# Host layouts of q, k and v for the loads of an attention stage

## The chip, the cores and the metric

The program runs on one core of a Trainium2 chip. The metric is the device time of one execution in microseconds; the time of a kernel is the median over its runs. A time read inside an execution counts from its first instruction and comes from one profiled execution.

## The reference

Three stages follow one another, all in float32:

```
scores = q @ k^T / sqrt(64)               # 2 batches, 8 heads, 768 positions, 64 columns
keep   = (column < 4) | (0 <= row - column < 128)        # 4 sink columns and a window
a      = softmax(where(keep, scores, -1e9));   x = a @ v  # 1536 tokens x 512
x      = x + gate * (relu(x @ w1[e]) @ w2[e])  for tokens with x @ w_skip > 0,
         e = argmax(x @ w_gate)           # 8 experts, 512 -> 1024 -> 512
h      = x @ w_in                         # 512 -> 2048
out    = ((a0 + a1 h + a2 h^2 + a3 h^3) / (1 + |b0||h| + |b1| h^2 + 1e-6)) @ w_out
```

The host may lay arrays out anew (transpose, repeat, pad) before the launch; it does no arithmetic.

## The kernel before

The program is a row of blocks, one behind the other: attention, routing, experts, and the last stage. The engines of a block start when the block before it has ended. The change touches only attention and the host's layouts.

Attention works in four groups: two batches times two halves of the heads, four heads each (G = 4, `GROUPS` = 4). A group has six steps, one for each tile of 128 query rows (`z.QT` = 6); a step j scores its tile against two tiles of keys, takes the softmax, transposes the probabilities and weighs v. The steps form a pipeline: in its turn j TensorE runs `fill(j)` (some matmuls without use, for four values of j), the transposes of step j - 2, the scores of step j, the sink scores of step j + 1, and the weighing of v of step j - 3 (lines 326 to 333). Every engine runs its instructions in the order written, and waits are counts of semaphores.

To keep float32 exactness, q and k are split into a high and a low part in a shorter form. The partitions hold 64 columns of a head twice: k appears in both halves, and in q's tile one half is made the low part. So q and k are loaded twice, into partitions 0 to 63 and 64 to 127 (lines 156 to 162). They arrive by thirds of the sequence (256 positions, `THIRDS` = 3) into `k_raw` and `q_raw`, one buffer each for all groups. The first third of group 0 is split by VectorE (lines 411 to 418); later thirds get k's high part from VectorE (`high_k`, line 466) or ScalarE (`high_k_act`), q's high part from ScalarE (`high_q`), and both low parts from GpSimd (lines 224 to 236). The load of the next group's third waits until the low part of the same third has been taken (`k_low_ready`, `q_low_ready`).

All of attention's loads are issued by SyncE, in this order for each group: k and q of third 0, of third 1, of third 2, then v (lines 148 to 173). v goes to `v_sb` (six tiles of 128 rows, four heads, 66 columns of which 64 are v's) with one DMA a head, in runs of 64 floats. Its first four rows go to `v_sink` once more, a block of four partitions for each head, also one DMA a head; the rest of `v_sink` is zero from a memset of GpSimd. v waits for these memsets in group 0 (`zeroed`, `sink_ones`), and from group 2 on for the steps that still read the buffer. The k load of the next group stands behind v in SyncE's order.

VectorE's order matters too. In its turn j it runs the softmax of step j - 1, places the sink columns of step j, normalises step j - 4, and, in every second turn, casts a k third of the next group (line 483), for which it waits for the load. The cast of the first k third of group 1 stands in turn 2, ahead of the softmax of step 2:

```python
            for j in range(STEPS + 1 + LAG_O):
                if 0 <= j - 1 < STEPS:
                    softmax(j - 1)
                if j < STEPS and place(j)[1] >= 2:
                    place_sinks(j)
                ...
                    if i % 2 == 1 and n + 1 < GROUPS:
                        high_k((n + 1) * THIRDS + i // 2)
```

Of the kernel before, what the change touches and what calls it, by code (L numbers as in the profile page):

```python
# [5 lines left out]
ALU = mybir.AluOpType  # L6
ACT = mybir.ActivationFunctionType
AX_X = mybir.AxisListType.X
F32 = mybir.dt.float32
# [4 lines left out]
P = 128  # L14
# [7 lines left out]
class Shapes:  # L22


    def __init__(self, q, w1, w_in):
        self.B, self.H, self.DH, self.S = q.shape
        assert 2 * self.DH == P
# [12 lines left out]
        self.EXPERT_TILES = self.N // P  # L40

        self.NOWHERE = 2 ** 11
        assert self.N <= self.NOWHERE


def attention(nc, z, keep, q, k, v, w_route, rows_dram, mixed_dram, n_sink, window):

    G = z.H // 2
    GC = G * z.DH
# [5 lines left out]
    THIRDS = 3  # L55
    THIRD = z.S // THIRDS
# [6 lines left out]
    with ExitStack() as ctx:  # L63
        sb = lambda name, shape, dt=F32: ctx.enter_context(nc.sbuf_tensor(name, shape, dt))
        ps = lambda name, shape, dt=F32: ctx.enter_context(nc.psum_tensor(name, shape, dt))
        sem = lambda name: ctx.enter_context(nc.semaphore(name))

        raw = [sb(f"{n}_raw", [P, G, z.S]) for n in "kq"]

        q_first = keep.early[:].rearrange("p c d -> p (c d)")[:, 0:G * z.S].rearrange("p (h s) -> p h s", h=G)  # L70
        q_split = [q_first, sb("q_split1", [P, G, z.S], F32R)[:]]
        k_split = [keep.work[:, g * 2 * G * z.S:(g + 1) * 2 * G * z.S].rearrange("p (w h s) -> p w h s", w=2, h=G) for g in range(2)]
        k_sink = [sb(f"k_sink{g}", [P, G, 2, n_sink], F32R) for g in range(2)]
        v_sb = [sb(f"v_sb{g}", [P, z.QT, G, VW]) for g in range(2)]
        v_sink = [sb(f"v_sink{g}", [G * n_sink, G, VW]) for g in range(2)]
# [58 lines left out]
        def third(p):  # L134

            return slice(p * THIRD, (p + 1) * THIRD)
# [8 lines left out]
        @block.sync  # L145
        def _(sp):

            for n in range(GROUPS):
                b, g = n // 2, n % 2
                heads = slice(g * G, (g + 1) * G)  # L150
                for p in range(THIRDS):
                    count, c = n * THIRDS + p, third(p)
                    if n > 0:

                        sp.wait_ge(k_low_ready, count - THIRDS + 1)
                    for part in (slice(0, z.DH), slice(z.DH, P)):
                        sp.dma_start(raw[0][part, :, c], k[b, heads, :, c].rearrange("h d s -> d h s")).then_inc(k_loaded[p], 16)
                    if n > 0:

                        sp.wait_ge(q_low_ready, count - THIRDS + 1)  # L160
                    for part in (slice(0, z.DH), slice(z.DH, P)):
                        sp.dma_start(raw[1][part, :, c], q[b, heads, :, c].rearrange("h d s -> d h s")).then_inc(q_loaded[p], 16)

                if n == 0:
                    sp.wait_ge(zeroed, 7)
                    sp.wait_ge(sink_ones, 4)
                if n >= 2:

                    sp.wait_ge(normed, (n - 1) * z.QT)
                for h in range(G):  # L170
                    c = g * GC + h * z.DH
                    sp.dma_start(v_sb[g][:, :, h, 0:z.DH], v[b, :, c:c + z.DH].rearrange("(i p) c -> p i c", p=P)).then_inc(v_loaded[g], 16)
                    sp.dma_start(v_sink[g][h * n_sink:(h + 1) * n_sink, h, 0:z.DH], v[b, 0:n_sink, c:c + z.DH]).then_inc(v_loaded[g], 16)

            sp.dma_start(keep.w_route[:, :, 0:z.E + 1], w_route.rearrange("(k p) c -> p k c", p=P)).then_inc(keep.w_route_loaded, 16)

            for b in range(z.B):
                sp.wait_ge(normed, 2 * (b + 1) * z.QT)
                for rows in (rows_dram, mixed_dram):
                    sp.dma_start(rows[b * z.S:(b + 1) * z.S, :].rearrange("(t p) d -> p t d", p=P),  # L180
                                 keep.x_tok[:, b * z.QT:(b + 1) * z.QT, :]).then_inc(keep.rows_stored, 16)

        @block.gpsimd
        def _(pool):
# [39 lines left out]
            for count in range(1, GROUPS * THIRDS):  # L224
                n, p = divmod(count, THIRDS)
                g, c = n % 2, third(p)
                q_hi = q_split[g][z.DH:, :, c]

                pool.wait_ge(k_high_ready, count + 1)
                pool.wait_ge(k_low_ready, count)  # L230
                pool.wait_ge(q_low_ready, count)
                pool.tensor_tensor(k_split[g][:, 1, :, c], raw[0][:, :, c], k_split[g][:, 0, :, c].bitcast(F32), ALU.subtract).then_inc(k_low_ready, 1)  # L232

                pool.wait_ge(q_high_ready, count + 1)
                pool.wait_ge(k_low_ready, count + 1)
                pool.tensor_tensor(q_hi, raw[1][z.DH:, :, c], q_hi.bitcast(F32), ALU.subtract).then_inc(q_low_ready, 1)

        @block.tensor
        def _(pe):
# [96 lines left out]
        def _(act):  # L336

            def high_k_act(p):

                act.wait_ge(k_loaded[p], 32)  # L340
                act.activation(k_split[0][:, 0, :, third(p)], raw[0][:, :, third(p)], ACT.Copy).then_inc(k_high_ready, 1)

            def high_q(count):

                n, p = divmod(count, THIRDS)
                act.wait_ge(q_loaded[p], (n + 1) * 32)
                if count > 0:
                    act.wait_ge(q_high_ready, count)
                act.activation(q_split[n % 2][:, :, third(p)], raw[1][:, :, third(p)], ACT.Copy).then_inc(q_high_ready, 1)

            def sink_keys(n):

# [55 lines left out]
        def _(dve):  # L408

            c = third(0)  # L410
            dve.wait_ge(q_loaded[0], 32)
            nc.vector.tensor_copy(q_split[0][:, :, c], raw[1][:, :, c]).then_inc(q_high_ready, 1)
            dve.wait_ge(k_high_ready, 1)
            nc.vector.tensor_tensor(k_split[0][:, 1, :, c], raw[0][:, :, c], k_split[0][:, 0, :, c].bitcast(F32),
                                    ALU.subtract).then_inc(k_low_ready, 1)
            dve.wait_ge(q_high_ready, 1)
            q_hi = q_split[0][z.DH:, :, c]
            nc.vector.tensor_tensor(q_hi, raw[1][z.DH:, :, c], q_hi.bitcast(F32), ALU.subtract).then_inc(q_low_ready, 1)
            dve.wait_ge(masks_ready, 4)

            def softmax(j):
# [44 lines left out]
            def high_k(count):  # L466

                n, p = divmod(count, THIRDS)
                dve.wait_ge(k_loaded[p], (n + 1) * 32)
                dve.wait_ge(k_high_ready, count)  # L470
                nc.vector.tensor_copy(k_split[n % 2][:, 0, :, third(p)], raw[0][:, :, third(p)]).then_inc(k_high_ready, 1)  # L471

            for j in range(STEPS + 1 + LAG_O):
                if 0 <= j - 1 < STEPS:
# [982 lines left out]
            rounds(body)  # L1457


def program(nc, q, k, v, w_route, w1, w2, w_in, w_out, coef, out, n_sink, window):  # L1460
    z = Shapes(q, w1, w_in)
    keep = Kept()
    rows_dram = nc.dram_tensor("rows_dram", [z.N, z.D], F32).ap()
    mixed_dram = nc.dram_tensor("mixed_dram", [z.N, z.D], F32).ap()
    with ExitStack() as ctx:
# [13 lines left out]
        with ExitStack() as stages:  # L1479
# [12 lines left out]
            attention(nc, z, keep, q, k, v, w_route, rows_dram, mixed_dram, n_sink, window)  # L1492
# [31 lines left out]
```

## Time and profile before

| what | value |
| --- | --- |
| time, median of 3 runs | 589.51 us (588.82 to 591.97) |
| profiled execution, its span from first to last instruction | 588.9 us (the profile has no other time for it) |
| instructions | 9184 |
| TensorE busy | 553.5 us (94%) |
| VectorE, ScalarE, GpSimd busy | 67%, 54%, 47% |
| mean granted TensorE clock | 0.965 |
| moved by DMA | 74.56 MB, 127 GB/s on the mean |
| SyncE issues: k, q | 24 each, 256 KB |
| SyncE issues: v_sb, v_sink | 16 of 192 KB, 16 of 1 KB |

The names in the profile: PE is TensorE's matmul and PEld its weight load, DVE is VectorE, ACT ScalarE, POOL GpSimd, SPq the queue of SyncE that issues DMAs. L157 is line 157 of the kernel. An arrow reads "written from": `work<-k_raw` writes the tile `work` (the split k lies there) from `k_raw`. "x8" is the number of instructions merged in a row of the order of time; [2.35 <-DVE probs L452] is the idle time ahead of it and the instruction that ended it. In such a row a pair of instructions with one time beside it lasts that time together.

### The profile page before, as it was taken

Reading aid. Unit: us, or ns where it says so; the run is one execution under the profiler, and the core shown is the slowest. Engines: PE = TensorE matmul, PEld = TensorE weight load, DVE = VectorE, ACT = ScalarE, POOL = GpSimd, SP = SyncE. Lnnn points to the kernel's source line nnn. Section 1 sums busy time; section 2 is a strip of 40 time slices with the busy share of each in tenths; the row PEclk is TensorE's granted clock in tenths of the full one; section 3 lists DMA queues with packets and bytes.
Section 4 is the critical chain, followed back from the end, with each engine's and each line's share of the span. In section 5 each row is a group of like instructions: output and inputs, shape, how many; then the busy total and the mean of one; then the engine's idle time right before and its main releaser. Section 6 shows DMA issues by size and latency. Waiting matters only on the chain. (4 is left out here: it accounts for less than half of the span.)

```text
span 588.9 us, 9184 instructions
## 1 busy us (share of the span) xinstructions
PE 553.5 (94%) x3200; PEld 483.0 (82%) x3201; DVE 395.9 (67%) x426; ACT 315.6 (54%) x557; POOL 277.0 (47%) x233
## 2 busy tenths in 40 slices
PE   6799999998869999999957999999999999999997
PEld 6799999987759999999956888888888888888885
DVE  3466877730732626576605999888898888888884
ACT  3576767643301435454506876665665655755653
POOL 5745546000021122100004999966667667667663
PEclk9888999998868999999979999999999999999999
DMA  9994655008924848999431221000200000100001
GB/s 202 231 234 114 169 126 217 3 0 319 416 86 122 320 179 325 392 390 383 169 110 46 71 72 53 37 18 2 89 19 0 1 1 2 71 1 0 1 1 72
DMA packets 50856, 74.56 MB, mean 127 GB/s; under 512 B 16111, under 2 KB 28399, under 8 KB 50816
## 3 DMA queue, kind: packets, MB, share of 16 engines
q1 hardware_dynamic: 47648, 65.06, 34.6%
q10 hardware_dynamic: 1728, 5.24, 2.8%
q0 software_dynamic: 1440, 3.73, 1.9%
q8 instruction: 24, 0.39, 0.3%
q14 instruction: 16, 0.13, 0.1%
HBM read 63.21 MB, written 11.80 MB: 127 GB/s over the span
## 5 line engine op out<-in xcount | busy, mean ns | idle before, releaser
L1444 DVE RECIPROCAL den<-den 128x512 f32<-128x512 f32 x48 | 160.9, 3353 | 33.6 <-POOL den L1250 33.6
L1301 PE MATMUL moe_h_ps<-x_hi,work 128*128 128x512 f32 x384 | 95.7, 391 | 3.3 <-DVE g L1449 2.7
L1250 POOL TENSOR_TENSOR den<-den,side 128x512 f32<-128x512 f32 x48 | 62.2, 1296 | 77.5 <-ACT den L1374 77.5
L1301 PEld LDWEIGHTS moe_h_ps<-x_hi,work 128*128 128x128 f32 x384 | 72.0, 188 | 20.0 <-DVE g L1449 3.2
L915 PEld LDWEIGHTS h_ps<-x_tok,w_sb 128*128 128x128 f32 x576 | 68.2, 198 | 2.3 <-issue 1.7
L915 PE MATMUL h_ps<-x_tok,w_sb 128*128 128x128 f32 x576 | 68.4, 281 | 1.4 <-ACT x_tok L942 1.4
L1243 POOL TENSOR_TENSOR g_lo<-g,g_hi 128x512 fp32r<-128x512 f32 x48 | 62.1, 1295 | 3.3 <-ACT g_hi L1396 3.3
L1252 POOL TENSOR_TENSOR g<-g,square 128x512 f32<-128x512 f32 x48 | 62.0, 1293 | 2.6 <-ACT g L1379 2.6
L1368 ACT ACTIVATE square<-moe_h_ps 128x512 f32<-128x512 f32 x48 | 28.7, 597 | 63.3 <-PE moe_h_ps L1301 63.3
L1320 PE MATMUL o_ps<-w_out_hi,g_hi 128*128 128x512 f32 x144 | 57.6, 400 | 0.4 <-ACT g_hi L1396 0.4
L1321 PE MATMUL o_ps<-w_out_lo,g_hi 128*128 128x512 f32 x144 | 57.0, 396 | 0.0
L768 DVE TENSOR_TENSOR w_lo<-w_raw,w_hi 128x1024 fp32r<-128x1024 f32 x32 | 37.9, 1221 | 23.6 <-ACT w_hi L759 23.6
L1301 PE MATMUL moe_h_ps<-x_lo,work 128*128 128x512 f32 x192 | 51.4, 390 | 0.0
L322 PEld LDWEIGHTS out_ps<-v_sb,probsT 128*128 128x128 f32 x352 | 42.0, 195 | 5.5 <-issue 4.8
L322 PE MATMUL out_ps<-v_sb,probsT 128*128 128x66 f32 x352 | 45.1, 281 | 0.0
L1396 ACT ACTIVATE g_hi<-g 128x512 fp32r<-128x512 f32 x48 | 30.5, 636 | 26.2 <-DVE g L1449 18.9
L232 POOL TENSOR_TENSOR work<-k_raw,work 128x1024 fp32r<-128x1024 f32 x11 | 26.0, 2362 | 37.6 <-DVE work L471 32.4
L1301 PEld LDWEIGHTS moe_h_ps<-x_lo,work 128*128 128x128 f32 x192 | 36.0, 188 | 7.5
L738 POOL DMA_INDIRECT xs<-rows_dram,slot_token x9 | 9.4, 1049 | 68.7 <-DVE x_tok L1020 53.2
L1314 PE MATMUL o_ps<-w_out_hi,g_lo 128*128 128x512 f32 x144 | 41.1, 397 | 0.6 <-POOL g_lo L1243 0.6
L759 ACT ACTIVATE w_hi<-w_raw 128x1024 fp32r<-128x1024 f32 x32 | 31.5, 1046 | 18.3 <-PE y_ps L928 14.6
L370 ACT ACTIVATE probsT<-probsT_ps 128x512 f32<-128x512 f32 (+1 forms) x48 | 24.6, 560 | 30.5 <-PE probsT_ps L302 30.4
(176 smaller groups left out, 1060.2 us busy)
## 6 DMA issues: line engine op xcount, KB each, us to landing
w_raw<-in_w SPq DMA_DIRECT2D x32, 512.0 KB, 7.4
w_sb<-in_w SPq DMA_DIRECT2D x8, 2048.0 KB
k_raw<-in_k SPq DMA_DIRECT2D x24, 256.0 KB, 4.7
q_raw<-in_q SPq DMA_DIRECT2D x24, 256.0 KB, 5.4
x_tok<-in_w_in ACTq DMA_DIRECT2D x8, 512.0 KB, 6.1
v_sb<-in_v SPq DMA_DIRECT2D x16, 192.0 KB
rows_dram<-x_tok SPq DMA_DIRECT2D x2, 1536.0 KB, 6.8
mixed_dram<-x_tok SPq DMA_DIRECT2D x2, 1536.0 KB, 10.8
```

The lines of the kernel that those rows point to most:

```text
L322: mm = pe.matmul(sums_ps[:, h, :], probsT[j % 2][:, h, side, :], v_sb[g][:, i - 1 + side, h, :], start=i < 2 and side == (1 if i == 0 else ...
L759: nc.scalar.activation(keep.w2_hi[:, f, :], keep.w2_raw[:, f, :], ACT.Copy).then_inc(keep.w2_hi_ready, 1)
L768: nc.vector.tensor_tensor(keep.w2_lo[:, f, :], keep.w2_raw[:, f, :], keep.w2_hi[:, f, :].bitcast(F32), ALU.subtract).then_inc(keep.w2_lo_r ...
L915: mm = pe.matmul(h_ps[:, f, :], w1_sb[par][:, k, f * P:(f + 1) * P], xT[:, k, :], start=k == 0, stop=k == z.KD - 1)
L1243: pool.tensor_tensor(g_lo[c % 2][:], g[c % DEEP][:], g_hi[c % 2][:].bitcast(F32), ALU.subtract).then_inc(g_lo_ready, 1)
L1250: pool.tensor_tensor(den[d][:], den[d][:], side[c % 2][:], ALU.add).then_inc(den_ready, 1)
L1252: pool.tensor_tensor(g[d][:], g[d][:], square[c % 2][:], ALU.mult).then_inc(num2_ready, 1)
L1301: mm = pe.matmul(h_ps[bank % HB][:], w[:, k, f], x[:, k, :], start=n == 0 and k == 0, stop=n == len(parts) - 1 and k == z.KD - 1)
L1314: return pe.matmul(o_ps[i][:], g_lo[c % 2][:, tok(i)], w_high(c), start=False, stop=c == C - 1)
L1320: pe.matmul(o_ps[i][:], g_hi[c % 2][:, tok(i)], w_high(c), start=c == 0, stop=False)
L1321: pe.matmul(o_ps[i][:], g_hi[c % 2][:, tok(i)], w_low(c), start=False, stop=False)
L1444: nc.vector.reciprocal(den[d][:], den[d][:]).then_inc(inv_ready, 1)
```

## The change

The host now lays q and k out as [batch, half of the heads, third, 128, head, position in the third]: the 64 columns twice, one below the other, and for each partition a run of 4 heads times 256 positions, 4 KB. `k_raw` and `q_raw` get the shape [128, third, head, position]. A third of k or q is one DMA over 128 partitions instead of two over 64. v is laid out as [batch, half, 128, tile, head, column] and loaded with one DMA for a group; its runs in `v_sb` stay 64 floats, since the tile has two columns more. The first rows of v come as an array of their own with the zeros in it, 16 partitions by four heads by 64 columns, in one DMA. The semaphores count 16 for a third instead of 32, and 32 for v in a group instead of 32 a head. The engines read the raw tiles as `raw[0][:, p]` in place of `raw[0][:, :, c]`.

```diff
-        raw = [sb(f"{n}_raw", [P, G, z.S]) for n in "kq"]
+        raw = [sb(f"{n}_raw", [P, THIRDS, G, THIRD]) for n in "kq"]
...
                 for p in range(THIRDS):
-                    count, c = n * THIRDS + p, third(p)
+                    count = n * THIRDS + p
                     if n > 0:
                         sp.wait_ge(k_low_ready, count - THIRDS + 1)
-                    for part in (slice(0, z.DH), slice(z.DH, P)):
-                        sp.dma_start(raw[0][part, :, c], k[b, heads, :, c].rearrange("h d s -> d h s")).then_inc(k_loaded[p], 16)
+                    sp.dma_start(raw[0][:, p], k[b, g, p]).then_inc(k_loaded[p], 16)
                     if n > 0:
                         sp.wait_ge(q_low_ready, count - THIRDS + 1)
-                    for part in (slice(0, z.DH), slice(z.DH, P)):
-                        sp.dma_start(raw[1][part, :, c], q[b, heads, :, c].rearrange("h d s -> d h s")).then_inc(q_loaded[p], 16)
+                    sp.dma_start(raw[1][:, p], q[b, g, p]).then_inc(q_loaded[p], 16)
...
-                for h in range(G):
-                    c = g * GC + h * z.DH
-                    sp.dma_start(v_sb[g][:, :, h, 0:z.DH], v[b, :, c:c + z.DH].rearrange("(i p) c -> p i c", p=P)).then_inc(v_loaded[g], 16)
-                    sp.dma_start(v_sink[g][h * n_sink:(h + 1) * n_sink, h, 0:z.DH], v[b, 0:n_sink, c:c + z.DH]).then_inc(v_loaded[g], 16)
+                sp.dma_start(v_sb[g][:, :, :, 0:z.DH], v[b, g]).then_inc(v_loaded[g], 16)
+                sp.dma_start(v_sink[g][:, :, 0:z.DH], v_first[b, g]).then_inc(v_loaded[g], 16)
...
-                pool.tensor_tensor(k_split[g][:, 1, :, c], raw[0][:, :, c], k_split[g][:, 0, :, c].bitcast(F32), ALU.subtract).then_inc(k_low_ready, 1)
+                pool.tensor_tensor(k_split[g][:, 1, :, c], raw[0][:, p], k_split[g][:, 0, :, c].bitcast(F32), ALU.subtract).then_inc(k_low_ready, 1)
...
-                    pe.wait_ge(v_loaded[g], 32 * G * (b + 1))
+                    pe.wait_ge(v_loaded[g], 32 * (b + 1))
...
-                dve.wait_ge(k_loaded[p], (n + 1) * 32)
+                dve.wait_ge(k_loaded[p], (n + 1) * 16)
...
-    turned = lambda a: np.ascontiguousarray(a.transpose(0, 1, 3, 2))
+    G = H // 2
+    third = S // 3
+
+    def turned(a):
+        a = a.reshape(B, 2, G, 3, third, D).transpose(0, 1, 3, 5, 2, 4)
+        return np.ascontiguousarray(np.concatenate([a, a], axis=3))
+
+    def first_rows(a):
+        rows = np.zeros((B, 2, G, n_sink, G, D), a.dtype)
+        for h in range(G):
+            rows[:, :, h, :, h] = a.reshape(B, 2, G, S, D)[:, :, h, :n_sink]
+        return rows.reshape(B, 2, G * n_sink, G, D)
+
     arrays = {
-        "q": turned(q), "k": turned(k), "v": np.ascontiguousarray(v.transpose(0, 2, 1, 3)).reshape(B, S, H * D),
+        "q": turned(q), "k": turned(k),
+        "v": np.ascontiguousarray(v.reshape(B, 2, G, S // 128, 128, D).transpose(0, 1, 4, 3, 2, 5)),
+        "v_first": first_rows(v),
```

The other places change in the same manner: the remaining waits and readers of the raw tiles, the shapes, and the new argument `v_first` handed down.

## Rows read from the trace of the kernel before

**Rows 1.** The page's slices: busy tenths of the DMA engines in 40 slices of 14.7 us.

```profile
...
DMA  9994655008924848999431221000200000100001
...
```

**Rows 2.** Waits from 0 to 140 us: engine, line, releaser, us in total, times, longest.

```profile
...
DVE early L412 <- DMA q_raw<-in_q: 7.8, 1, 7.8
...
DVE work L471 <- DMA k_raw<-in_k: 6.9, 1, 6.9
...
ACT q_split L349 <- DMA q_raw<-in_q: 3.3, 1, 3.3
...
```

**Rows 3.** Stretches: PE, PEld, DVE, ACT, POOL busy us; TensorE clock, DMA share, GB/s.

```profile
...
2.00:4.00 2.00, 1.93 (x9) 1.93 (x10) 0.00 (x0) 0.08 (x1) 2.00 (x6) 1.00 0.81 208
...
30.00:32.00 2.00, 1.98 (x11) 1.86 (x10) 1.46 (x5) 0.54 (x2) 0.14 (x1) 0.50 1.11 238
...
3.00:15.00 12.00, 9.04 (x62) 8.67 (x60) 5.61 (x7) 4.46 (x8) 6.70 (x18) 1.00 1.10 246
15.50:19.00 3.50, 2.71 (x16) 2.74 (x17) 0.87 (x2) 1.61 (x2) 3.19 (x3) 0.73 1.39 215
...
136.00:140.00 4.00, 3.66 (x18) 3.48 (x17) 0.00 (x0) 1.42 (x3) 0.00 (x0) 0.57 1.05 393
...
148.50:156.00 7.50, 5.70 (x49) 5.28 (x47) 5.27 (x11) 4.48 (x8) 0.00 (x0) 1.00 1.03 424
...
```

**Rows 4.** SyncE's DMA issues in order of time: start us, us held, line, tile.

```profile
...
0.80 1.39 SPq L157 DMA_DIRECT2D k_raw<-in_k  x2
...
8.89 0.54 SPq L172 DMA_DIRECT2D v_sb<-in_v  x1
9.47 1.59 SPq L173 DMA_DIRECT2D v_sink<-in_v  x1
...
16.76 0.45 SPq L173 DMA_DIRECT2D v_sink<-in_v  x1
17.25 1.26 SPq L157 DMA_DIRECT2D k_raw<-in_k  x2
...
133.75 0.36 SPq L180 DMA_DIRECT2D rows_dram<-x_tok  x1
...
```

**Rows 5.** Engines in order of time, 0 to 28 us: start us, us, instructions, [idle before].

```profile
...
2.07 7.89 PE L493 MATMUL out_ps<-ident 128*128 128x128 f32 x48 [2.07 <-POOL ident L188]
...
5.52 0.52 POOL L219 MEMSET w_route_sb<- 128x512 f32 x1
...
7.95 0.70 DVE L412 CAST early<-q_raw 128x1024 fp32r<-128x1024 f32 x1 [7.81 <-DMA q_raw<-in_q]
...
9.81 1.22 DVE L418 TENSOR_TENSOR early<-q_raw,early 64x1024 fp32r<-64x1024 f32 x1
...
13.80 2.35 POOL L236 TENSOR_TENSOR early<-q_raw,early 64x1024 fp32r<-64x1024 f32 x1
...
16.29 0.58 PE L284 MATMUL out_ps<-k_sink,early 128*128 128x8 f32 x4 [3.04 <-POOL early L236]
...
20.59 1.20 PE L267 MATMUL scores_ps<-work,early 128*128 128x256 f32 x8
...
23.79 1.21 PE L267 MATMUL scores_ps<-work,early 128*128 128x256 f32 x8
23.95 0.70 DVE L471 CAST work<-k_raw 128x1024 fp32r<-128x1024 f32 x1 [6.85 <-DMA k_raw<-in_k]
24.56 1.22 DVE L429 SCALAR_TENSOR_TENSOR probs<-scores_ps,mask 128x1024 f32<-128x1024 f32 x1
...
27.35 0.98 PE L284 MATMUL out_ps<-k_sink,early 128*128 128x8 f32 x4 [2.35 <-DVE probs L452]
...
```

**Rows 6.** TensorE in order of time, 30 to 41 us, columns as before.

```profile
...
30.34 1.91 PE L302 MATMUL probsT_ps<-ident,probs 128*128 128x128 f32 x8
...
36.24 1.04 PE L302 MATMUL probsT_ps<-ident,probs 128*128 128x128 f32 x8
...
40.74 1.04 PE L302 MATMUL probsT_ps<-ident,probs 128*128 128x128 f32 x8
...
```

More of the change, by code:

```diff
@@ L25, in __init__ @@
     def __init__(self, q, w1, w_in):
-        self.B, self.H, self.DH, self.S = q.shape
-        assert 2 * self.DH == P
+        self.B, halves, thirds, twice, group, third = q.shape
+        self.H, self.DH, self.S = halves * group, twice // 2, thirds * third
+        assert twice == P
         self.D = self.H * self.DH
@@ L43, in __init__, with attention @@
         assert self.N <= self.NOWHERE
-def attention(nc, z, keep, q, k, v, w_route, rows_dram, mixed_dram, n_sink, window):
+def attention(nc, z, keep, q, k, v, v_first, w_route, rows_dram, mixed_dram, n_sink, window):
     G = z.H // 2
@@ L149, in _ @@
                 b, g = n // 2, n % 2
-                heads = slice(g * G, (g + 1) * G)
                 for p in range(THIRDS):
-                    count, c = n * THIRDS + p, third(p)
+                    count = n * THIRDS + p
                     if n > 0:
                         sp.wait_ge(k_low_ready, count - THIRDS + 1)
-                    for part in (slice(0, z.DH), slice(z.DH, P)):
-                        sp.dma_start(raw[0][part, :, c], k[b, heads, :, c].rearrange("h d s -> d h s")).then_inc(k_loaded[p], 16)
+                    sp.dma_start(raw[0][:, p], k[b, g, p]).then_inc(k_loaded[p], 16)
                     if n > 0:
                         sp.wait_ge(q_low_ready, count - THIRDS + 1)
-                    for part in (slice(0, z.DH), slice(z.DH, P)):
-                        sp.dma_start(raw[1][part, :, c], q[b, heads, :, c].rearrange("h d s -> d h s")).then_inc(q_loaded[p], 16)
+                    sp.dma_start(raw[1][:, p], q[b, g, p]).then_inc(q_loaded[p], 16)
                 if n == 0:
@@ L231, in _ @@
                 pool.wait_ge(q_low_ready, count)
-                pool.tensor_tensor(k_split[g][:, 1, :, c], raw[0][:, :, c], k_split[g][:, 0, :, c].bitcast(F32), ALU.subtract).then_inc(k_low_ready, 1)
+                pool.tensor_tensor(k_split[g][:, 1, :, c], raw[0][:, p], k_split[g][:, 0, :, c].bitcast(F32), ALU.subtract).then_inc(k_low_ready, 1)
                 pool.wait_ge(q_high_ready, count + 1)
                 pool.wait_ge(k_low_ready, count + 1)
-                pool.tensor_tensor(q_hi, raw[1][z.DH:, :, c], q_hi.bitcast(F32), ALU.subtract).then_inc(q_low_ready, 1)
+                pool.tensor_tensor(q_hi, raw[1][z.DH:, p], q_hi.bitcast(F32), ALU.subtract).then_inc(q_low_ready, 1)
         @block.tensor
@@ L338, in high_k_act @@
             def high_k_act(p):
-                act.wait_ge(k_loaded[p], 32)
-                act.activation(k_split[0][:, 0, :, third(p)], raw[0][:, :, third(p)], ACT.Copy).then_inc(k_high_ready, 1)
+                act.wait_ge(k_loaded[p], 16)
+                act.activation(k_split[0][:, 0, :, third(p)], raw[0][:, p], ACT.Copy).then_inc(k_high_ready, 1)
             def high_q(count):
                 n, p = divmod(count, THIRDS)
-                act.wait_ge(q_loaded[p], (n + 1) * 32)
+                act.wait_ge(q_loaded[p], (n + 1) * 16)
                 if count > 0:
                     act.wait_ge(q_high_ready, count)
-                act.activation(q_split[n % 2][:, :, third(p)], raw[1][:, :, third(p)], ACT.Copy).then_inc(q_high_ready, 1)
+                act.activation(q_split[n % 2][:, :, third(p)], raw[1][:, p], ACT.Copy).then_inc(q_high_ready, 1)
             def sink_keys(n):
@@ L410, in _ @@
             c = third(0)
-            dve.wait_ge(q_loaded[0], 32)
-            nc.vector.tensor_copy(q_split[0][:, :, c], raw[1][:, :, c]).then_inc(q_high_ready, 1)
+            dve.wait_ge(q_loaded[0], 16)
+            nc.vector.tensor_copy(q_split[0][:, :, c], raw[1][:, 0]).then_inc(q_high_ready, 1)
             dve.wait_ge(k_high_ready, 1)
-            nc.vector.tensor_tensor(k_split[0][:, 1, :, c], raw[0][:, :, c], k_split[0][:, 0, :, c].bitcast(F32),
+            nc.vector.tensor_tensor(k_split[0][:, 1, :, c], raw[0][:, 0], k_split[0][:, 0, :, c].bitcast(F32),
                                     ALU.subtract).then_inc(k_low_ready, 1)
@@ L417, in _ @@
             q_hi = q_split[0][z.DH:, :, c]
-            nc.vector.tensor_tensor(q_hi, raw[1][z.DH:, :, c], q_hi.bitcast(F32), ALU.subtract).then_inc(q_low_ready, 1)
+            nc.vector.tensor_tensor(q_hi, raw[1][z.DH:, 0], q_hi.bitcast(F32), ALU.subtract).then_inc(q_low_ready, 1)
             dve.wait_ge(masks_ready, 4)
@@ L468, in high_k @@
                 n, p = divmod(count, THIRDS)
-                dve.wait_ge(k_loaded[p], (n + 1) * 32)
+                dve.wait_ge(k_loaded[p], (n + 1) * 16)
                 dve.wait_ge(k_high_ready, count)
-                nc.vector.tensor_copy(k_split[n % 2][:, 0, :, third(p)], raw[0][:, :, third(p)]).then_inc(k_high_ready, 1)
+                nc.vector.tensor_copy(k_split[n % 2][:, 0, :, third(p)], raw[0][:, p]).then_inc(k_high_ready, 1)
             for j in range(STEPS + 1 + LAG_O):
@@ L1457, in _, with program @@
             rounds(body)
-def program(nc, q, k, v, w_route, w1, w2, w_in, w_out, coef, out, n_sink, window):
+def program(nc, q, k, v, v_first, w_route, w1, w2, w_in, w_out, coef, out, n_sink, window):
     z = Shapes(q, w1, w_in)
@@ L1491, in program @@
             keep.rows_stored = ctx.enter_context(nc.semaphore("own_rows_stored"))
-            attention(nc, z, keep, q, k, v, w_route, rows_dram, mixed_dram, n_sink, window)
+            attention(nc, z, keep, q, k, v, v_first, w_route, rows_dram, mixed_dram, n_sink, window)
             keep.w1_sb = [own(f"w1_sb{i}", [P, z.KD, z.F]) for i in range(2)]
```

## The prediction

> **What bounds the kernel now.** I read the page's slices first. The DMA engines are at nine tenths in the first three slices of 14.7 us [rows 1], which is the first third of attention, and much lower in the next slices of attention. So the change, which touches only attention's loads, can matter at the start; whether it does is a question of who waits for a load. The table of waits for the stretch of attention answers it [rows 2]: VectorE waited 7.8 us for the first q third and 6.9 us, once, for a k third; ScalarE waited 3.3 us for a q third. After that no engine waits for a load again, although the loads of groups 2 and 3 are still to come: what follows is paced by TensorE at about 4.5 us a step (36.24 to 40.74) [rows 6]. Attention ends as a block at 133.75 us, where SyncE stores its last rows [rows 4]; routing, experts and the last stage begin only behind it, so I count what attention gains at its start as a gain of the whole.
>
> The two waits, in order of time. The first q third comes at 7.95 us; VectorE splits q and k until 11.03, GpSimd then subtracts for the second third until 16.15, TensorE scores the sinks of step 2 at 16.29, runs its fill and comes to the scores of step 2 at 20.59 and of step 3 at 23.79 [rows 5]. The second: VectorE, in order, stands at the cast of the first k third of group 1 until 23.95 (L471); behind it queue the softmax of step 2 (24.56) and the sink columns of step 3, and for these TensorE idles 2.35 us before 27.35 [rows 5]. After this idleness TensorE runs at half its clock: 0.50 at 30 to 32 us [rows 3], which is 1.2 instead of 2.4 GHz.
>
> Why is that k third so late? Its DMA is issued at 17.25 us, behind the v loads, which SyncE issues from 8.89 to 17.21 us: an issue of v_sink takes 1.59 us when the queue is full and 0.45 us when it isn't [rows 4]. And it lies behind 12 DMAs of 256 KB for k and q and 768 KB of v.
>
> **The change part by part.**
>
> *k and q in one DMA of 128 partitions, runs of 4 KB.* Same bytes: 3.15 MB for group 0, 524 KB a third. Their rate today is 246 GB/s at a full queue (3 to 15 us) [rows 3]. The trace has no load of exactly this form early on; the nearest rows are loads over 128 partitions, which moved 393 GB/s in DMAs of 512 KB with 2 KB runs (136 to 140 us) and 424 GB/s with 4 KB runs (148.5 to 156 us) [rows 3]. Bounds: 246 (nothing won) to 424; I take 408, between the two rows of 128 partitions, since only half a row's form differs.
> First bytes: 208 GB/s from 2 to 4 us [rows 3] are 416 KB by 4.0 us; at 246 GB/s they began at 2.31. q's first third (1.05 MB in all) was moved at 4.0 + 0.632/0.246 = 6.57 and used at 7.95, so completion takes about 1.35 us. At 408 GB/s it is moved at 2.31 + 2.57 = 4.88 and usable at 6.23: 1.7 us earlier (1.6 by 393, 1.8 by 424, 0 by 246). The chain VectorE, GpSimd, TensorE up to 16.29 follows it, since its other inputs (k's and q's second third, by 7.5 and 8.8 us) come earlier too. One thing caps the move: the keep-warm matmuls end at 9.96 us (2.07 + 7.89) [rows 5], so the first scores gain 1.2 us, not 1.7; they aren't last on the way to 16.29, so I cost that at nothing. **First term: -1.7 us.**
>
> The Trainium skill speaks against the size of this (DMA: Bandwidth & Descriptors, Rules for kernel authors and the measured table of its Bandwidth section): it wants at least 1 MiB in a DMA for full bandwidth and gives 341 GB/s at 1 MB, and these DMAs hold 0.5 MiB. By 341 the first q third would be usable at 2.31 + 3.08 + 1.35 = 6.74, 1.2 us earlier instead of 1.7. The row of 136 to 140 us, 393 GB/s with DMAs of 512 KB one behind the other, doesn't agree, and I keep 1.7.
>
> *Issues.* Twelve issues for k and q become six, eight for v become two in each group. A k issue takes about 0.7 us [rows 4]; even at that price six are out by 5 us, and v can go at about 6.1 us, when GpSimd's last memset that it waits for is done (5.52 + 0.52) [rows 5], instead of 8.89. v is still 256 B runs, 3072 of them, now in one DMA: its issue isn't in the trace. Lower bound one v issue as it is, 0.54 us; upper bound SyncE is held until all of v has moved. v moves at 215 GB/s (15.5 to 19 us) [rows 3]: k and q done at 2.31 + 3.15/0.408 = 10.0, v (0.80 MB with its first rows, which now carry zeros, 16 KB instead of 4) at 13.75. With the free SyncE the k third of group 1 is moved by 15.0 and usable at 16.4; with the held one it is issued at 13.8, starts 1.5 us later (as 0.80 to 2.31), and is usable at 13.8 + 1.5 + 1.3 + 1.35 = 17.95. I take the upper bound, because SyncE was held like this before.
>
> *What is late next.* VectorE needs scores of step 2 for the next softmax: 20.59 + 1.20 - 1.7 = 20.1. The cast takes 0.68, so the k third has to be there by 19.4; there are 1.5 us to spare even with the held SyncE, and the wait goes from VectorE's path altogether. From that softmax to the sink scores that TensorE waited for is 27.35 - 24.56 = 2.8 us: 22.9. TensorE itself is only through the scores of step 3 at 23.79 + 1.21 - 1.7 = 23.3. So its own order is last, the 2.35 us idleness is gone in full (bounds 0 to 2.35), and 27.35 becomes 23.3. **Second term: -2.35 us.**
>
> *The clock.* Half clock came behind this idleness. The step from 30.34 to 36.24 took 5.90 us against 4.50 for the next; its eight transposes 1.91 against 1.04 [rows 6]. Without the idle stretch I expect the full clock: 1.4 us for that step, and of the 3.0 us from 27.35 to 30.34, also slow, I take 0.6, a fifth, since I can't tell how much of it other engines set. Bounds: 0 (the clock drops all the same) to 3.3 (half of the 6.7 slow us to 34). **Third term: -2.0 us.**
>
> *At nothing.* The new tile order of k and q (the operands are read as one run of 1024 instead of four of 256) is hidden in nothing but also removes no elements; loads of groups 1 to 3 lie beside TensorE's steps, none was waited for; v lands at about 15 us and is first used after 23.3. v for group 1 goes out behind the thirds of group 1, and its first use lies six steps of 4.5 us behind that of group 0.
>
> **Sum:** -1.7 - 2.35 - 2.0 = -6.05 us. The page gives the profiled execution by its span, 588.9 us, 0.6 below the median 589.5 of the runs: 582.9 by the span, 583.4 by the median.
>
> **The rivals.**
>
> *The clock drops anyway (584.9 to 585.4).* TensorE still idles before the sink scores of step 2 (3.04 us before 16.29 [rows 5]), and other stretches may now fall into half clock. Then only -4.05 holds, and some 0.5 of the third term: 585. For it: the clock follows TensorE's history, which the change shifts. Against: behind 14.6 us I find no TensorE idleness over half a microsecond any more.
>
> *The rate doesn't rise (588.1).* If the DMA engines get the new loads in 1 KB runs after all (four heads, each 256 long, not merged into one run), or the 246 GB/s isn't a matter of run and partitions, the first q third stays at 7.95; only v's issues no longer delay the k third. k and q are moved at 2.31 + 3.15/0.246 = 15.1, v at 18.8, the k third at 20.95, usable at 22.3, the softmax after the cast at 23.1 instead of 24.56: -1.45 and the idleness, so the slow clock, stays. Against: the loads of 128 partitions at 393 and more. The Trainium skill (DMA: Bandwidth & Descriptors, Rules for kernel authors) says that two transfers to the two halves of the partitions share the same 16 engines, so that joining them adds no engine; by that the gain hangs on the run length alone, and no row of 1 KB runs over 128 partitions tells.
>
> *v's single DMA is the new wait (592.5).* 3072 small runs in one DMA might run on a part of the engines. On a quarter of them v would move at 215/4 = 54 GB/s, 14.9 us, until 24.9; the k third behind it is usable at 24.9 + 1.3 + 1.35 = 27.5 in place of 23.95, VectorE stands 3.6 us longer than now, the slow clock stays too: +3, after what the start gives back, 592 to 593. It decides from the point where v takes over 10 us (80 GB/s). Against: today's v loads have the same runs and 128 partitions and move 215.
>
> **How the numbers follow.** Forecast (all three terms, 581 to 584.4): 0.60. Clock drops anyway: 0.18. Rate doesn't rise: 0.14. v's DMA: 0.05. The rest, 0.03, is unplaced and goes to the slower half. Half a per cent, 2.9 us, is about what can be told from no change: faster is below 586.6 and holds the first two cases and little of the third, 0.79; same 0.14; slower 0.07. The range goes from 580.8 (all bounds at their best: -1.8, -2.35, -3.3, and 1 us of scatter in the runs) to 588.2, with the case of the unchanged rate inside; the forecast's own range is 581 to 584.4.
>
> **What would show it.** Right, if the changed profile has over 390 GB/s between 3 and 9 us; VectorE's first instruction near 6.2 us; no wait of VectorE for a k third over 1 us; TensorE without an idle stretch over 1 us after 15 us; and clock 1.00 from 23 to 32 us. The rate step is wrong if the first instruction stays near 7.9 us; the second if the cast at 16 to 18 us still waits until TensorE has its scores; the third if the clock is 0.50 in this stretch. If the start is 6 us ahead at 40 us but the attention doesn't end 6 us earlier, the count of a gain as a gain of the whole was wrong.

## The result

The changed kernel takes 582.22 us (median of 4 runs, 581.8 to 582.97) against 590.73 us of the kernel before on the same chip: ratio 0.985, 95% interval 0.9809 to 0.9892. The profiled execution has a span of 580.7 us against 588.9, 8.2 us less. The forecast was 583.4, with a range of 580.8 to 588.2, and a gain of 6.05 us. Runs of one kernel spread with the mean granted clock of TensorE: on the chips of the experiments nine runs of the kernel before took over 595 us at 0.950 to 0.957, and twenty took under 590 us at 0.961 to 0.971.

The waits of the stretch of attention (engine, line, releaser, us in total, times, longest) in the changed kernel. VectorE's two were 7.8 and 6.9 us before [rows 2]; ScalarE's wait of 3.3 us for a q third of group 1 is gone, and the last row is what it still waits for a q third of group 0:

```profile
DVE early L409 <- DMA q_raw<-in_q: 5.3, 1, 5.3
...
DVE work L468 <- DMA k_raw<-in_k: 1.5, 1, 1.5
...
ACT early L346 <- DMA q_raw<-in_q: 0.4, 1, 0.4
```

SyncE's issues (start, us held): v and its first rows stand at 6.04 and 6.76 us, and SyncE is held for 6.34 us at the second, so the k third of group 1 leaves at 13.15 instead of 17.25; attention's last rows are stored from 125.43 instead of 133.75 [rows 4]. The last row is the program's last store of the output.

```profile
6.04 0.68 SPq L169 DMA_DIRECT2D v_sb<-in_v  x1
6.76 6.34 SPq L170 DMA_DIRECT2D v_sink<-in_v_first  x1
13.15 0.58 SPq L157 DMA_DIRECT2D k_raw<-in_k  x1
...
125.43 0.36 SPq L177 DMA_DIRECT2D rows_dram<-x_tok  x1
...
577.50 1.02 SPq L1214 DMA_DIRECT2D out<-o_sb  x2
```

The same store in the kernel before:

```profile
585.68 1.03 SPq L1217 DMA_DIRECT2D out<-o_sb  x2
```

The engines in order of time (start, us, instructions, idle before). These rows answer to [rows 5, 6]:

```profile
5.42 1.15 DVE L409 CAST early<-q_raw 128x1024 fp32r<-128x1024 f32 x1 [5.27 <-DMA q_raw<-in_q]
5.50 0.51 POOL L216 MEMSET w_route_sb<- 128x512 f32 x1
...
14.45 0.58 PE L281 MATMUL out_ps<-k_sink,early 128*128 128x8 f32 x4 [3.06 <-POOL early L233]
...
16.72 0.69 DVE L468 CAST work<-k_raw 128x1024 fp32r<-128x1024 f32 x1 [1.46 <-DMA k_raw<-in_k]
...
19.94 1.23 DVE L426 SCALAR_TENSOR_TENSOR probs<-scores_ps,mask 128x1024 f32<-128x1024 f32 x1 [2.52 <-PE scores_ps L264]
...
21.87 1.19 PE L264 MATMUL scores_ps<-work,early 128*128 128x256 f32 x8
...
22.90 0.50 PE L281 MATMUL out_ps<-k_sink,early 128*128 128x8 f32 x4
...
24.90 1.03 PE L299 MATMUL probsT_ps<-ident,probs 128*128 128x128 f32 x8
...
29.03 1.04 PE L299 MATMUL probsT_ps<-ident,probs 128*128 128x128 f32 x8
```

The first q third comes at 5.42 instead of 7.95 us, the sink scores of step 2 at 14.45 instead of 16.29, those of step 4, for which TensorE had idled, at 22.90 instead of 27.35, the transposes of step 2 at 24.90 instead of 30.34, of step 3 at 29.03 instead of 36.24. VectorE still waits 1.46 us for the k third at 16.72, but its next softmax stands at 19.94 behind a wait of 2.52 us for scores, so this costs nothing.

Stretches (busy us of PE, PEld, DVE, ACT, POOL; TensorE clock, DMA share, GB/s). The half clock that stood at 30 to 32 us [rows 3] is now full, and one near 18 us is left:

```profile
0.00:2.00 2.00, 0.00 (x0) 0.01 (x1) 0.02 (x1) 1.22 (x2) 1.34 (x8) 1.00 0.12 20
2.00:4.00 2.00, 1.93 (x9) 1.93 (x10) 0.00 (x0) 0.08 (x1) 2.00 (x6) 1.00 0.95 354
4.00:6.00 2.00, 2.00 (x11) 2.00 (x11) 0.58 (x1) 1.06 (x1) 1.84 (x14) 1.00 0.92 317
...
12.00:14.00 2.00, 0.00 (x0) 0.00 (x0) 1.97 (x2) 2.00 (x5) 2.00 (x1) 1.00 1.15 194
...
18.00:20.00 2.00, 2.00 (x14) 2.00 (x12) 0.06 (x1) 1.96 (x6) 1.83 (x2) 0.59 1.02 406
...
30.00:32.00 2.00, 2.00 (x15) 1.52 (x13) 1.33 (x2) 2.00 (x6) 2.00 (x1) 1.00 0.70 221
...
56.00:58.00 2.00, 2.00 (x15) 1.52 (x13) 1.13 (x3) 1.92 (x5) 2.00 (x1) 1.00 1.03 414
```

So the gain is 4.45 us at 22.90, 7.21 at 29.03 and 8.32 at the end of attention. From there to the last stores of the output it is 452.1 us in the changed kernel (577.50 less 125.43) and 451.9 before (585.68 less 133.75): in this pair of profiles the gain of attention was a gain of the whole. That the two agree to 0.2 us is in part luck: over all twelve profiles this remainder takes 451.3 to 455.2 us, and 454.6 in a second profile of the changed kernel (`e9_changed_again`).

### The profile page after: what moved, and what is told of

Its sections match the earlier page's. It is cut to its first block and busy times, and to the rows that moved or that the text cites. A ratio compares the mean times of both kernels' runs of the same rounds, so it can differ in the third digit from the quotient of the medians.

```text
span 580.7 us, 9136 instructions
## 1 busy us (share of the span) xinstructions
PE 548.1 (94%) x3200; PEld 477.9 (82%) x3201; DVE 396.6 (68%) x426; ACT 315.5 (54%) x557; POOL 277.8 (48%) x233
## 5 line engine op out<-in xcount | busy, mean ns | idle before, releaser
L1298 PE MATMUL moe_h_ps<-x_hi,work 128*128 128x512 f32 x384 | 97.1, 395 | 3.9 <-DVE g L1446 2.7
L912 PEld LDWEIGHTS h_ps<-x_tok,w_sb 128*128 128x128 f32 x576 | 67.0, 195 | 2.3 <-issue 1.7
```

The source lines that it names most:

```text
L912: mm = pe.matmul(h_ps[:, f, :], w1_sb[par][:, k, f * P:(f + 1) * P], xT[:, k, :], start=k == 0, stop=k == z.KD - 1)
L1298: mm = pe.matmul(h_ps[bank % HB][:], w[:, k, f], x[:, k, :], start=n == 0 and k == 0, stop=n == len(parts) - 1 and k == z.KD - 1)
```

## The experiments

There were ten runs, in three groups; each was compared with runs of the kernel before on its own chip. Where a difference of a few us is at stake I read the profiles stage by stage, because the medians of the kernel before spread by some us from chip to chip.

**The four loads: run length or partitions?** The change did two things to k and q at once. Two kernels each do one.

`e3_128_1k`: one DMA over 128 partitions, but into the old tile, so in runs of 1 KB.

```diff
-        raw = [sb(f"{n}_raw", [P, THIRDS, G, THIRD]) for n in "kq"]
+        raw = [sb(f"{n}_raw", [P, G, z.S]) for n in "kq"]
...
-                    sp.dma_start(raw[0][:, p], k[b, g, p]).then_inc(k_loaded[p], 16)
+                    sp.dma_start(raw[0][:, :, third(p)], k[b, g, p]).then_inc(k_loaded[p], 16)
```

> One DMA over 128 partitions for a third of k or q, but in runs of 1 KB (four to a partition). Theory P (64 partitions held the rate at 246 GB/s): 340 GB/s or more between 3 and 9 us, VectorE's first instruction at 5.4 to 6.2 us, span 580.5 to 583. Theory R (the run length held it): 246 GB/s, first instruction near 7.5 us, span 586 to 589.

`e4_64_4k`: runs of 4 KB, but two DMAs of 64 partitions.

```diff
-                    sp.dma_start(raw[0][:, p], k[b, g, p]).then_inc(k_loaded[p], 16)
+                    for part in (slice(0, z.DH), slice(z.DH, P)):
+                        sp.dma_start(raw[0][part, p], k[b, g, p, part]).then_inc(k_loaded[p], 16)
```

> Runs of 4 KB, but two DMAs of 64 partitions for a third of k or q. Theory P (64 partitions held the rate): about 246 GB/s between 3 and 9 us, VectorE's first instruction near 7.5 us, span 586 to 589. Theory R (run length): 390 GB/s or more, first instruction at 5.4 to 6.2 us, span 580.5 to 583.

The stretch of 3 to 9 us, the last number GB/s, in the kernel before (64 partitions, 1 KB; its second row is used further down):

```profile
3.00:9.00 6.00, 6.00 (x39) 6.00 (x38) 1.05 (x2) 1.06 (x1) 3.12 (x16) 1.00 1.09 251
54.00:58.00 4.00, 4.00 (x24) 4.00 (x24) 1.37 (x6) 2.49 (x6) 2.67 (x2) 0.58 0.23 53
```

In `e4_64_4k` (64 partitions, 4 KB):

```profile
3.00:9.00 6.00, 6.00 (x45) 6.00 (x44) 1.22 (x2) 1.06 (x1) 3.10 (x16) 1.00 1.06 242
```

In `e3_128_1k` (128 partitions, 1 KB):

```profile
3.00:9.00 6.00, 6.00 (x44) 6.00 (x43) 2.32 (x3) 1.90 (x2) 3.10 (x16) 1.00 1.05 341
```

In the changed kernel (128 partitions, 4 KB):

```profile
3.00:9.00 6.00, 6.00 (x43) 6.00 (x42) 3.55 (x3) 1.77 (x2) 3.55 (x16) 1.00 0.96 350
54.00:58.00 4.00, 4.00 (x32) 3.46 (x31) 3.01 (x7) 3.77 (x9) 3.67 (x2) 1.00 0.97 357
```

251 and 242 GB/s with two DMAs over 64 partitions, 341 and 350 with one over 128: over this stretch the rate goes with the partitions and hardly with the run length. In the other profiles the halves moved 255 to 264 (1 KB) and one DMA over 128 partitions 352 to 397 (4 KB). Theory P holds on both sides, with one rival left open: with the partitions, the number and size of the DMAs changed too (two of 256 KB against one of 512 KB), and no run loads a third of k or q over 128 partitions in two DMAs. The first q third is in use at 7.79 us in `e4_64_4k` and at 6.65 in `e3_128_1k`:

```profile
7.79 0.69 DVE L411 CAST early<-q_raw 128x1024 fp32r<-128x1024 f32 x1 [7.64 <-DMA q_raw<-in_q]
```

```profile
6.65 0.69 DVE L409 CAST early<-q_raw 128x1024 fp32r<-128x1024 f32 x1 [6.51 <-DMA q_raw<-in_q]
```

So the length of the runs does have a part: 128 partitions with 4 KB are in use at 5.42 and with 1 KB at 6.65. The rate isn't the same at the start, where it counts. From 2 to 4 us `e3_128_1k` moves 230 GB/s:

```profile
2.00:4.00 2.00, 1.93 (x9) 1.93 (x10) 0.00 (x0) 0.08 (x1) 2.00 (x6) 1.00 0.71 230
```

The changed kernel moves 354 there. With 292 GB/s from 4 to 6 us, the first k and q thirds of `e3_128_1k` are moved at about 6.0 us by my estimate, against 4.95 in the changed kernel (worked out below). The longer issue, 0.68 us with 1 KB against 0.39 with 4 KB, may be part of it; I haven't split that off. For the end it mattered little: `e3_128_1k` took 583.33 us, ratio 0.9895 (0.9829 to 0.9961), its attention ends 0.65 us later than the changed kernel's. `e4_64_4k` took 592.26 us, ratio 1.0023 (0.9987 to 1.0058): no gain at all, although v was joined there too. My expectation of 340 or more was met; the first instruction, expected at 5.4 to 6.2, was later.

The Trainium skill has the reason that fits (SBUF — State Buffer, "Door 1: The DMA port swizzle"): partitions 0 to 63 are reached through 8 of the 16 DMA ports, for which it gives about 218 GB/s. The traces agree in kind: 242 and 251 GB/s, somewhat above, with the DMAs of both halves following one another in the queue. No run here shows a port itself.

**k and q, or v?** `e1_kq_only` leaves v as it was.

```diff
-                sp.dma_start(v_sb[g][:, :, :, 0:z.DH], v[b, g]).then_inc(v_loaded[g], 16)
-                sp.dma_start(v_sink[g][:, :, 0:z.DH], v_first[b, g]).then_inc(v_loaded[g], 16)
+                for h in range(G):
+                    c = g * GC + h * z.DH
+                    sp.dma_start(v_sb[g][:, :, h, 0:z.DH], v[b, :, c:c + z.DH].rearrange("(i p) c -> p i c", p=P)).then_inc(v_loaded[g], 16)
+                    sp.dma_start(v_sink[g][h * n_sink:(h + 1) * n_sink, h, 0:z.DH], v[b, 0:n_sink, c:c + z.DH]).then_inc(v_loaded[g], 16)
```

> k and q as in the changed kernel, v as before (eight DMAs a group). Theory A (the gain comes from the k and q loads over 128 partitions): span 580 to 582, some 8 us under the kernel before; VectorE's first instruction at 5.4 us as in the changed kernel (7.95 before); SyncE issues v from 6.0 us on and the k third of group 1 well before 13.15 us, VectorE doesn't wait for it over 1.5 us. Rival B (v's single DMA carries at least a third of the gain, by freeing SyncE): span 584 or more, the k third of group 1 issued later than 13.15 us and VectorE waiting over 3 us at its cast.

`e2_v_only` leaves k and q as they were, and joins v.

> v and its first rows in one DMA each, k and q as before. Theory A: first VectorE instruction stays at 7.9 us; SyncE is held behind v until about 18 us, so the k third of group 1 is issued no earlier than the 17.25 us of before; span 588 to 591, no gain. Rival B: the k third is usable by 21 us instead of 23.95 and the span falls to 586 or below.

The rows of `e1_kq_only` (first q third, issue of the k third of group 1, its cast), and of `e2_v_only` (the same, with the issue of v's first rows):

```profile
5.50 1.07 DVE L411 CAST early<-q_raw 128x1024 fp32r<-128x1024 f32 x1 [5.36 <-DMA q_raw<-in_q]
...
12.56 0.34 SPq L157 DMA_DIRECT2D k_raw<-in_k  x1
...
16.66 0.69 DVE L470 CAST work<-k_raw 128x1024 fp32r<-128x1024 f32 x1 [1.59 <-DMA k_raw<-in_k]
```

```profile
8.02 0.69 DVE L410 CAST early<-q_raw 128x1024 fp32r<-128x1024 f32 x1 [7.88 <-DMA q_raw<-in_q]
...
9.52 7.53 SPq L171 DMA_DIRECT2D v_sink<-in_v_first  x1
...
17.09 1.28 SPq L157 DMA_DIRECT2D k_raw<-in_k  x2
...
23.54 0.69 DVE L469 CAST work<-k_raw 128x1024 fp32r<-128x1024 f32 x1 [6.04 <-DMA k_raw<-in_k]
```

With k and q alone everything is there: 5.50 and 16.66 us against 5.42 and 16.72 of the changed kernel, attention ends at 125.26 (125.43), 583.37 us, ratio 0.9871 (0.9808 to 0.9934). The span of its profile, 583.0, is above the 580 to 582 that I expected, and that lies behind attention (454.5 us there). Eight v DMAs let the k third go at 12.56, no later than one does (13.15, and 12.21 in `e9_changed_again`). With v alone SyncE is held 7.53 us instead of stopping four times, the k third goes at 17.09 us (17.25 before) and is in use at 23.54 (23.95): no gain, 593.18 us, ratio 1.0034 (0.9996 to 1.0072). Theory A holds; joining v does nothing measurable here. As I read these rows, what holds SyncE is how fast v and what lies ahead of it moves, not how many issues carry it.

**Idleness and the clock.** `e5_cast_later` is the kernel before with the cast behind the softmax of step 2.

```diff
-                    if i % 2 == 1 and n + 1 < GROUPS:
+                    if i % 2 == 1 and n + 1 < GROUPS and j != 2:
                         high_k((n + 1) * THIRDS + i // 2)
+                    if j == 3:
+                        high_k(THIRDS)
```

> The kernel before with one move: VectorE's cast of the first k third of group 1 stands one turn later, behind the softmax of step 2; all loads as before. Theory A (terms two and three of the prediction: the cast's wait makes TensorE idle 2.35 us, and this idleness brings the half clock): the sink scores that stood at 27.35 us come at about 25.0, no half clock between 27 and 34 us, transposes of step 3 at 31.5 to 32.5 instead of 36.24, span 4 to 5.5 us under the kernel before. Rival C (the clock falls anyway, by the idleness ahead of 16.3 us): half clock between 27 and 34 us stays, span 2 to 2.5 us under. Rival D (another load is late in its place): TensorE idles as long elsewhere before 30 us, span within 1 us of before.

```profile
24.77 0.50 PE L284 MATMUL out_ps<-k_sink,early 128*128 128x8 f32 x4
...
25.52 1.06 ACT L349 ACTIVATE q_split<-q_raw 128x1024 fp32r<-128x1024 f32 x1 [2.68 <-DMA q_raw<-in_q]
...
29.53 0.27 PE L299 MATMUL sink_ps<-ident,sink_probs 128*16 128x128 f32 x1 [3.31 <-ACT sink_probs L386]
```

The sink scores come at 24.77, as theory A said, so the cast's wait did set TensorE's idleness. But the idleness only moves: ScalarE waits 2.68 us for the q third behind that k third (L349; 3.3 us before [rows 2]), in front of its next exponentials, and TensorE idles 3.31 us before 29.53. Half clock follows from about 30.3 to 40.5 us, and attention ends at 134.91; 591.38 us, ratio 0.9986 (0.9943 to 1.0029). Rival D holds: with loads as late as these, moving the cast doesn't win the second term, since both thirds are late. The prediction had ScalarE's 3.3 us in its rows and didn't price it as what would be late next.

`e6_warm_before` is the kernel before with matmuls in the idle stretch; nothing else moves.

```diff
+                    if j == 3:
+                        keep_warm(pe, keep, sink_ps[:, 0:P], 9)
                     if sink_step(j + 1) > 0:
                         pe.wait_ge(sinks_placed, sink_step(j + 1))
```

> The kernel before with 9 unused matmuls for TensorE in the idle stretch of 25.0 to 27.35 us; no load and no wait is moved, the matmuls write a bank that is free then. Theory A (idleness costs the clock by itself): 27 to 34 us at full clock, transposes of step 2 near 29.4 and of step 3 near 33.5 instead of 36.24, span 2 to 3 us under the kernel before. Rival C (the half clock has nothing to do with this idleness): half clock stays, span within 0.7 us of before.

VectorE's cast, TensorE's rows (the 9 matmuls are 18 instructions there), and the stretch of 30 to 32 us:

```profile
22.79 0.69 DVE L473 CAST work<-k_raw 128x1024 fp32r<-128x1024 f32 x1 [5.64 <-DMA k_raw<-in_k]
...
24.82 2.17 PE L495 MATMUL sink_ps<-ident 128*128 128x128 f32 x18
...
26.74 0.59 PE L286 MATMUL out_ps<-k_sink,early 128*128 128x8 f32 x4
...
29.00 1.03 PE L304 MATMUL probsT_ps<-ident,probs 128*128 128x128 f32 x8
...
33.14 1.03 PE L304 MATMUL probsT_ps<-ident,probs 128*128 128x128 f32 x8
```

```profile
30.00:32.00 2.00, 2.00 (x20) 2.00 (x19) 1.38 (x2) 2.00 (x6) 1.50 (x1) 1.00 1.17 235
```

The clock is 1.00 where it was 0.50, the transposes of step 2 come at 29.00 (30.34 before), of step 3 at 33.14 (36.24), and attention ends at 129.45 instead of 133.75. Not all of the 3.1 us at step 3 is the clock: in this execution the k third was in use at 22.79 instead of 23.95, though nothing changed its load, and the sink scores that TensorE had idled for stand at 26.74 instead of 27.35. From these to the transposes of step 3 it is 6.40 us against 8.89, so half clock behind this idleness cost 2.5 us. The last 1.2 of the 4.3 us come later, from a stretch of 54 to 58 us that is taken up below. The whole gained less than the 2 to 3 us expected, and not clear of the noise: 588.91 us, ratio 0.996 (0.9913 to 1.0007). In its profile (span 587.9) the stages behind attention take 455.2 us to the last stores instead of 451.9. I see half-clock stretches at other places there (294 to 304 and 318 to 325 us), but haven't tested what places them.

**Can the start be made shorter still?** `e7_fill_moved` is the changed kernel with the fill of turn 2 put where TensorE idles anyway.

```diff
-    FILL = {2: 8, 3: 4, STEPS + 1: 4, STEPS + 2: 8}
+    FILL = {3: 4, STEPS + 1: 4, STEPS + 2: 8}
...
+                    if j == 1:
+                        keep_warm(pe, keep, sink_ps[:, 0:P], 10)
                     if i % 2 == 1:
                         pe.wait_ge(q_low_ready, n * THIRDS + (i + 1) // 2 + 1)
```

> The changed kernel with its fill of turn 2 (8 unused matmuls behind the sink scores, 14.89 to 17.43 us) moved ahead of the wait for q's second low part, where TensorE idles from 11.4 to 14.45 us (10 matmuls there, none behind). Theory A (TensorE's order from 14.45 us on sets the start, as the second term says): transposes of step 0 at 15.0 instead of 17.23 us, transposes of step 3 about 2 to 3 us before 29.03, and the half clock of 16.2 to 19.6 us goes; span 577 to 579. Rival E (the softmax chain of VectorE and ScalarE, or the k third of group 1 at 16.7 us, is last behind the fill): gain under 1 us, span 580 or more.

It took 582.12 us, ratio 0.981 (0.974 to 0.988), on a chip where the kernel before took 593.52. The half clock ahead of 20 us is gone; the span of its profile, 579.5, lies between what the two theories expected. So it ran again beside the changed kernel, together with a third that also moves the cast as in `e5_cast_later`.

> The changed kernel once more, on the same chip as the next two. Both theories: 581 to 584 us, SyncE's last rows of attention stored at 125 to 126 us, half clock once before 20 us and not again in attention.

> The kernel with the fill moved, again. Theory A (its 1.7 us at the end of attention are a gain of the whole): 1 to 2.5 us below the changed kernel of this chip, attention's last rows at 123.8 us. Rival F (later stages give it back by where their half-clock stretches fall): attention's end 1.7 us earlier, the time within 0.8 us of the changed kernel.

> The kernel with the fill moved and also the cast of the first k third of group 1 one turn later. There the cast stood in front of the softmax of step 2, waited 0.76 us for the load and took 2.03 us, until 18.03 us, while the scores lay ready at 16.3. Theory A (this cast is last for TensorE's 0.55 us of waiting at 20.73 and sets its order): attention's last rows 1 to 2 us before 123.8 us, time 1 to 2 us below the kernel with the fill moved. Rival G (GpSimd's low part of q's last third, done at 20.27, is last there anyway, and the cast delayed behind it takes the next softmax's time): within 0.6 us of it.

On that chip: before 590.75, the changed kernel 583.79 (ratio 0.9878, 0.9844 to 0.9911), fill moved 581.18 (0.9839, 0.98 to 0.9877), fill and cast moved 583.1 (0.9874, 0.9842 to 0.9906). The transposes of steps 0 and 3 with the fill moved (17.23 and 29.03 us in the changed kernel):

```profile
14.62 0.66 PE L301 MATMUL probsT_ps<-ident,probs 128*128 128x128 f32 x4
...
26.79 1.03 PE L301 MATMUL probsT_ps<-ident,probs 128*128 128x128 f32 x8
```

Attention ends at 123.64 (125.35 in the changed kernel beside it), 1.7 us earlier, and the five runs (579.0 to 582.1) lie below all but one of the changed kernel's six (581.7 to 585.1); the intervals of the ratios still overlap, so I call a gain of some 2 us likely and not settled. Moving the cast as well ended attention at 123.10, 0.5 us earlier where 1 to 2 were expected, and won no time: rival G, or later stages giving it back (453.0 us behind attention against 452.6 in these two profiles); I can't tell which.

## Why the prediction was right

The time came out within the range and near the forecast; the gain did so less, 8.2 us in the profiles against 6.05. The medians lie closer partly by luck, since the kernel before took 590.73 us in the comparison and I had counted from 589.5. All three terms measured larger than I had them, and 1.1 us came from outside the sum. Of my signs two were missed: 350 GB/s between 3 and 9 us instead of over 390, and a wait of VectorE of 1.46 us for a k third instead of at most 1. The lower end of the range, 580.8, lies about 0.3 below what the bounds given for it add up to.

*The first term, -1.7.* Measured -1.84 at the sink scores of step 2 (16.29 to 14.45), but by other sizes than mine, and by a path that I had not put last. The q third came 2.53 us earlier, not 1.7. My rate of 408 GB/s was too high (354 and 317 in the two stretches of 2 to 6 us); in its place completion was faster: 2 x 20 + 2 x 354 GB/s give 748 KB by 4.0 us, the 1.05 MB are moved at 4.95, and the cast starts 0.47 us later, where I had carried 1.35 us over from before. The Trainium skill's 341 GB/s at 1 MB (DMA: Bandwidth & Descriptors, Bandwidth), which I set aside, was the better size for the rate; its sum, 6.74 us, was still too late. Part of the lead was lost on VectorE: the cast took 1.15 us instead of 0.70, beside GpSimd's memset at 5.50, and ended 0.56 us behind the memset (for this see the last section), so VectorE's split is done at 9.03 instead of 11.03. And VectorE's chain is not last in these two profiles. ScalarE's copy of k's second third and the subtraction of GpSimd that leads to 16.29, before:

```profile
10.13 1.06 ACT L341 ACTIVATE work<-k_raw 128x1024 fp32r<-128x1024 f32 x1 [3.35 <-DMA k_raw<-in_k]
...
11.27 2.38 POOL L232 TENSOR_TENSOR work<-k_raw,work 128x1024 fp32r<-128x1024 f32 x1 [5.00 <-ACT work L341]
```

In the changed kernel, on the way to 14.45:

```profile
8.29 1.06 ACT L338 ACTIVATE work<-k_raw 128x1024 fp32r<-128x1024 f32 x1 [3.21 <-DMA k_raw<-in_k]
...
9.43 2.39 POOL L229 TENSOR_TENSOR work<-k_raw,work 128x1024 fp32r<-128x1024 f32 x1 [2.72 <-ACT work L338]
```

GpSimd waits for ScalarE, and ScalarE for k's second third, which is in use at 8.29 instead of 10.13: these 1.84 us are the term. I had put that third at 7.5 us and out of the way. It is close: ScalarE is through 0.2 to 0.3 us after VectorE, and in `e9_changed_again` VectorE is last (GpSimd starts at 9.21).

*The rate.* I left open whether run length or partitions won it, and gave "the rate doesn't rise" 0.14, and no row could tell. `e3_128_1k` settles it for the run length: 341 GB/s from 3 to 9 us with runs of 1 KB as before, though 1.2 us later at the first q third. The rule that I had put beside it (the Trainium skill, DMA: Bandwidth & Descriptors, Rules for kernel authors: two halves share the same 16 engines) is no reason against joining them. The row I leaned on, loads over 128 partitions, was the right one to lean on; the 2 and 4 KB runs in it were not the main point.

*The issues and v.* The held SyncE was the right end of the bounds: k third issued at 13.15 (forecast 13.8), in use at 16.72 (17.95), and needed by 19.4. That v's single DMA might run on a part of the engines did not come about: from 12 to 14 us, with v under way, 194 GB/s were moved, against 215 before [rows 3], and 185 in `e1_kq_only` with eight DMAs. But I credited v's issues with part of the earlier k third; `e1_kq_only` shows none.

*The second term, -2.35.* Measured -2.61: 27.35 to 22.90 less the first 1.84. TensorE's own order is last at 22.90, directly behind its scores (21.87 + 1.19), as forecast (23.3).

*The third term, -2.0, was mis-sized.* From 22.90 to 29.03 it is 6.13 us, before 8.89: -2.76; `e6_warm_before` gives 2.5 between the same places. Up to the transposes of step 2 it is 2.00 us against 2.99, so 0.99 where I had taken 0.6, a fifth of the time; from there to step 3 it is 4.13 against 5.90, so 1.77 where I had taken 1.4 by the next step's 4.50. The sum lies inside the bounds 0 to 3.3.

*What wasn't in the sum.* Another half-clock stretch before, 0.58 on the mean of 54 to 58 us, is 1.00 in the changed kernel (the second rows of the two stretches above). The gain grows there from 7.2 to 8.3 us: the missing 1.1. I had seen that stretches can move, and used it only as a rival with a loss (the clock drops anyway); it went the other way. I can't say why this stretch came before: TensorE was busy in it. Of the twelve profiles only that of the kernel before has it; `e2_v_only`, `e4_64_4k`, `e5_cast_later` and `e6_warm_before`, whose loads are slow too, don't. So this 1.1 may belong to that one execution and not to the change.

## What to carry to other kernels

A load that is split by partition halves moved at 242 to 264 GB/s here, with runs of 1 or 4 KB, and one DMA over 128 partitions at 341 to 397. Joining many small DMAs of the same partitions and runs (v) did nothing. Where a late load makes TensorE idle in a start-up, count the half clock behind it as well as the wait: here it cost about as much as the wait (2.5 to 2.8 us, against 2.6 for the wait), and a few unused matmuls in the gap took it away without touching the load. Follow every engine that the next step needs: the load that was last here was not the one with the longest wait.

## What had not been expected of the hardware

VectorE's cast of 128x1024 takes 0.68 to 0.70 us alone, and 2.23 us in the second row below, where it starts while GpSimd runs its subtraction. Engines in order of time in `e9_changed_again`:

```profile
15.35 2.36 POOL L229 TENSOR_TENSOR work<-k_raw,work 128x1024 fp32r<-128x1024 f32 x1 [1.27 <-ACT work L338]
16.03 2.23 DVE L468 CAST work<-k_raw 128x1024 fp32r<-128x1024 f32 x1 [0.53 <-DMA k_raw<-in_k]
```

GpSimd ends at 17.71, the cast at 18.26: it is done about 0.55 us behind GpSimd's end, whenever it started (17.48 and 18.03 with the fill moved, first run). All eight casts in the traces that start during this subtraction end 0.54 to 0.58 us behind it. The Trainium skill (SBUF — State Buffer, "SBUF: two separate sides") says that the two engines share a pair of ports, which one of them holds for a whole instruction while the other waits; the rows agree. An earlier load can thus run into a neighbour that a late one missed.

Half clock can also last much longer than in the one profile of the kernel before. In `e2_v_only` the stretch of 36 to 38 us was at half clock too, and it stayed so to 49 us:

```profile
36.00:38.00 2.00, 2.00 (x11) 2.00 (x11) 0.32 (x3) 0.00 (x0) 1.80 (x1) 0.50 0.82 211
```

Its attention ended at 139.62, and that of `e4_64_4k`, with the same long stretch, at 140.28. What makes the stretch last is open: I have only one trace of each.
